# Two of five query units transposed by VectorE, and the first dense rows prepared in earlier batches

## The edit

The query units 5 and 6 are loaded in another layout (`q_runs`: four copies of the loads, each quarter of the partitions holding its own heads and 32 of the 64 dimensions, four tokens in a run), and one VectorE transpose of 32x32 blocks writes the projected operand `featT`. It stands between the reduce and the subtract of key units 3 and 4, in VectorE's turns one and two. TensorE's transposes and ScalarE's copies of these units go. In batches two to four the first key sum goes ahead of the projection of unit 2; the projection in the first query unit is cut in two around a transpose of the features; the exponentials of the next batch's first key unit are cut apart. The first dense rows are loaded and squared in the second batch and rooted and scaled in the third (the last third of them in the fourth). Their first transpose moves one unit ahead. At the end of the dense layer VectorE splits two of four pieces of the first expert's weights ahead of its last rows.

```diff
+                q_runs = sb(actx, "q_runs", [P, BY_VECTOR, HH, P // SQ * D])
+                q_nat = sb(actx, "q_nat", [P, NJ - BY_VECTOR, H, D])
...
                 def load_q(eng, b, j):
                     s, n = tiles[j]
+                    if j < BY_VECTOR:
+                        run = n // SQ * D
+                        for quad in range(P // SQ):
+                            r, c = divmod(quad, D // SQ)
+                            rows_of = q[bass.ds(b, 1), slice(r, H, 2), s:s + n, :].rearrange("b h (t x) d -> t (b h) (x d)", t=SQ)
+                            eng.dma_start(q_runs[quad * SQ:(quad + 1) * SQ, j, :, 0:run - c * SQ], rows_of[:, :, c * SQ:run]).then_inc(q_in[j], 16)
+                        return
...
+                def by_vector(u):
+                    return NJ <= u < NJ + BY_VECTOR
...
# TensorE, a unit
                                 sum_kv(b, j)
                                 project(b, u + 2)
-                                transpose_raw(b, u + 4)
+                                continue
+                            if u == 0:
+                                sum_kv(b, j)
+                                later(project, u + 2)
+                                later(transpose_raw, u + 4)
                                 continue
                             if u < NJ:
                                 later(project, u + 2)
                                 sum_kv(b, j)
-                                later(transpose_raw, u + 4)
+                                if not by_vector(u + 4):
+                                    later(transpose_raw, u + 4)
                                 continue
                             if u == NJ:
+                                project(b, u + 2, range(0, 2))
+                                later(transpose_raw, u + 4)
+                                transpose_phi(b, j, 0)
+                                project(b, u + 2, range(2, HH))
+                                transpose_phi(b, j, 1)
+                            else:
+                                for g in range(groups(u)):
+                                    transpose_phi(b, j, g)
                                 later(project, u + 2)
-                            for g in range(groups(u)):
-                                transpose_phi(b, j, g)
-                            if u > NJ:
-                                later(project, u + 2)
-                            later(transpose_raw, u + 4)
+                                later(transpose_raw, u + 4)
+                            if following is None and u == NU - 3:
+
+                                pe.wait_ge(t_evac, B * (NU - BY_VECTOR))
+                                transpose_x(0, 0)
...
# ScalarE, a unit
                             if u == NJ - 1:
+                                if b == 2:
+                                    root_rows(nc, act, rows, 0)
                                 keep_kv(b)
+                            if u == NU - 1:
+                                later(falling_exp, NU)
                             if u >= NJ:
                                 for g in range(groups(u)):
                                     evac_phi(b, j, g)
+                            if not by_vector(u + 4):
+                                later(evac_raw, u + 4)
                             if u == NU - 1:
-                                later(exps, NU)
-                            later(evac_raw, u + 4)
-                            if following is None and u == NJ:
-                                root_rows(nc, act, rows, 0)
+                                later(rising_exp, NU)
+                            if following is None and u == NU - 3:
+                                act.wait_ge(small_in, 32)
+                                act.wait_ge(wsplit, 4 * KT)
+                                evac_x(0, 0)
...
# VectorE
+                    def turn_q(b, u):
+                        j = u - NJ
+                        dve.wait_ge(q_in[j], q_run_arrivals(b))
+
+                        dve.wait_ge(p_done, (b * NU + u - 1) * 2)
+                        nc.vector.transpose(featT[:, u % 2].rearrange("p h (t x) -> p h x t", t=SQ),
+                                            q_runs[:, j].rearrange("p h (x d) -> p h x d", d=D)[:, :, :, 0:SQ]).then_inc(q_turned, 1)
+
                     def shift(b, u):
                         largest(b, u)
+                        if by_vector(u + 2):
+                            turn_q(b, u + 2)
                         subtract(b, u)
...
-                            if following is None and u == NJ - 1:
-
-                                dve.wait_ge(wsplit, 4 * KT)
-                                square_rows(nc, dve, rows, 0, stage[:, 0, 0:DM])
-                            if following is None and u == NJ + 1:
-                                scale_rows(nc, dve, rows, 0)
+                            if b == 1 and u == NJ + 2:
+                                square_rows(nc, dve, rows, 0, squares[:, :], range(0, 2))
+                            if b == 1 and u == NJ + 3:
+                                square_rows(nc, dve, rows, 0, squares[:, :], range(2, TB))
+                            if b == 2 and u == NJ + 2:
+                                invert_roots(nc, dve, rows, 0)
+                                scale_row(nc, dve, rows, 0)
+                            if b == 2 and u == NJ + 3:
+                                scale_row(nc, dve, rows, 1)
+                            if following is None and u == NJ + 2:
+                                scale_row(nc, dve, rows, 2)
...
         evac_row(0, 0)
+        split1(0, range(0, 2))
         last_rows()
-        split1(0)
+        split1(0, range(2, PIECES))
```

More of the change, by code:

```diff
@@ L136, in attention_moe_program @@
                 k_nat = sb(actx, "k_nat", [P, NJ, H, D])
-                q_nat = sb(actx, "q_nat", [P, NJ, H, D])
                 v_one = sb(actx, "v_one", [P, NJ, H, DV])
@@ L149, in attention_moe_program @@
                 zero_row = sb(actx, "zero_row", [4, ROW // 4])
+                SQ = 32
+                BY_VECTOR = 2
+                q_runs = sb(actx, "q_runs", [P, BY_VECTOR, HH, P // SQ * D])
+                q_nat = sb(actx, "q_nat", [P, NJ - BY_VECTOR, H, D])
+                squares = sb(actx, "squares", [P, DM])
                 psT = ps(actx, "psT")
@@ L162, in attention_moe_program @@
                 t_evac = sem("t_evac")
+                q_turned = sem("q_turned")
                 p_done = sem("p_done")
@@ L244, in load_q, with q_run_arrivals, nth_raw @@
                     s, n = tiles[j]
+                    if j < BY_VECTOR:
[5 more added lines that the diff above has]
+                        return
                     if j == TAIL:
                         for a in range(HALVES):
-                            eng.dma_start(q_nat[a * n:(a + 1) * n, j, 0:HH],
+                            eng.dma_start(q_nat[a * n:(a + 1) * n, j - BY_VECTOR, 0:HH],
                                           q[bass.ds(b, 1), a * HH:(a + 1) * HH, s:s + n, :].rearrange("b h s d -> s (b h) d")).then_inc(q_in[j], 16)
                         return
-                    eng.dma_start(q_nat[:, j], q[bass.ds(b, 1), :, s:s + n, :].rearrange("b h s d -> s (b h) d")).then_inc(q_in[j], 16)
+                    eng.dma_start(q_nat[:, j - BY_VECTOR], q[bass.ds(b, 1), :, s:s + n, :].rearrange("b h s d -> s (b h) d")).then_inc(q_in[j], 16)
+                def q_run_arrivals(b):
+                    return (b + 1) * 16 * (P // SQ)
+                def by_vector(u):
+                    return NJ <= u < NJ + BY_VECTOR
+                def nth_raw(b, u):
+                    return b * (NU - BY_VECTOR) + (u if u < NJ else u - BY_VECTOR)
                 def attention_sync(sp):
@@ L282, in batch @@
                                 load_v(sp, following, j)
-                        if following is None:
+                        if b == 1:
                             for jj in range(NJ):
@@ L288, in batch @@
                             if following is not None:
-                                sp.wait_ge(t_done, b * NU + NJ + j + 1)
+                                sp.wait_ge(*((q_turned, b * BY_VECTOR + j + 1) if j < BY_VECTOR else (t_done, nth_raw(b, NJ + j) + 1)))
                                 load_q(sp, following, j)
@@ L336, in attention_gpsimd @@
                             pool.dma_start(stage[:, n % 2, :], pieces[n + 2][0]).then_inc(stage_in[n % 2], 16)
+                    pool.wait_ge(wsplit, 4 * KT)
                 def attention_tensor(pe, transpose_x):
@@ L344, in transpose_raw @@
                         j = u % NJ
-                        src, arrived = (k_nat, k_in) if u < NJ else (q_nat, q_in)
+                        src, arrived = (k_nat[:, j], k_in) if u < NJ else (q_nat[:, j - BY_VECTOR], q_in)
                         pe.wait_ge(arrived[j], arrivals(j, b))
@@ L350, in transpose_raw, with project @@
```

(88 more changed lines are left out.)

## The computation

```python
def phi(x):                                        # x: q or k
    proj = np.einsum('bhsd,df->bhsf', x, w_phi)    # 64 -> 128 features
    proj = proj - np.max(np.abs(proj), axis=-1, keepdims=True)
    return np.concatenate([np.exp(proj), np.exp(-proj)], axis=-1)
q_p, k_p = (phi(q), phi(k))
kv = np.einsum('bhsf,bhsd->bhfd', k_p, v)
z = np.sum(k_p, axis=2)
num = np.einsum('bhsf,bhfd->bhsd', q_p, kv)
den = np.einsum('bhsf,bhf->bhs', q_p, z)[..., None] + 1e-06
x = num / den                                      # as rows [2304, 512]
...
rms = np.sqrt(np.mean(x * x, axis=-1, keepdims=True) + 1e-06)
xn = x / rms * rms_g
g = xn @ w_gate
out = (g / (1.0 + np.exp(-g)) * (xn @ w_val)) @ w_out   # then the experts
```

## Baseline

| | |
|---|---|
| time, median of 3 runs | 900.01 us (899.37 to 900.21) |
| the profiled execution | 898.63 us, its span 896.9 us |
| TensorE matmuls, busy | 877.3 us (98%), 7524 instructions |
| VectorE, busy | 456.1 us (51%), 1123 instructions |
| ScalarE, busy | 325.8 us (36%), 535 instructions |
| GpSimd, busy | 127.0 us (14%), 168 instructions |

### Profiler output for the unedited kernel

One profiled execution on the slowest core, in us unless ns is written; L12 is line 12 of the kernel. 1 busy time (PEld: TensorE's weight loads), 2 busy tenths in 40 slices (PEclk: granted clock), 3 DMA queues, 4 the chain that ended last, 5 costly groups with the idle time before them and its releaser, 6 DMA issues. The chain is left out here.

```text
span 896.9 us, 21375 instructions
## 1 busy us (share of the span) xinstructions
PE 877.3 (98%) x7524; PEld 779.7 (87%) x7525; DVE 456.1 (51%) x1123; ACT 325.8 (36%) x535; POOL 127.0 (14%) x168
## 2 busy tenths in 40 slices
PE   8999999899999999999999999999999999999997
PEld 6888888799999999999999999999778888888885
DVE  5676777643446426445542734554564424445521
ACT  5565665532331421232233133221533323345421
POOL 0038820000000100000010010001122122222112
PEclk9999999999999999999999999999999999999999
DMA  9778851232100200200020020000614314543311
GB/s 163 172 172 229 221 134 44 79 109 80 59 1 1 71 0 0 70 0 0 0 71 0 0 70 0 1 6 32 224 49 165 119 41 153 208 148 128 129 40 47
DMA packets 87404, 72.57 MB, mean 81 GB/s; under 512 B 66075, under 2 KB 66847, under 8 KB 87336
## 3 DMA queue, kind: packets, MB, share of 16 engines
q1 hardware_dynamic: 82120, 54.79, 21.3%
q0 software_dynamic: 5216, 16.84, 5.8%
HBM read 126.52 MB, written 14.82 MB: 158 GB/s over the span
## 5 line engine op out<-in xcount | busy, mean ns | idle before, releaser
L1340 ACT ACTIVATE silu<-psG 128x384 f32<-128x384 f32 x72 | 35.4, 492 | 259.5 <-PE psV L1108 259.5
L1487 DVE TENSOR_TENSOR hid<-psV,silu 128x384 f32<-128x384 f32 x72 | 40.1, 557 | 175.6 <-ACT silu L1340 175.6
L1108 PE MATMUL psG<-xT_hi,first_chunks 128*128 128x384 f32 x576 | 124.8, 338 | 0.0
L1108 PEld LDWEIGHTS psG<-xT_hi,first_chunks 128*128 128x128 f32 x576 | 103.0, 188 | 4.9
L1108 PE MATMUL psV<-xT_hi,last_chunks 128*128 128x384 f32 x432 | 98.8, 337 | 0.0
L1124 PE MATMUL psO<-wo_hi,hT_hi 128*128 128x512 f32 x216 | 85.3, 395 | 0.4 <-issue 0.4
L1124 PE MATMUL psO<-wo_hi,hT_lo 128*128 128x512 f32 x216 | 85.3, 395 | 0.0
L1124 PE MATMUL psO<-wo_lo,hT_hi 128*128 128x512 f32 x216 | 84.7, 392 | 0.0
L1019 POOL DMA_INDIRECT token_list<-token_i,slot_i x18 | 17.6, 976 | 434.4 <-DVE slot_i L1539 430.7
L1108 PEld LDWEIGHTS psV<-xT_hi,last_chunks 128*128 128x128 f32 x432 | 77.9, 188 | 0.0
L1489 DVE TENSOR_TENSOR hT_lo<-hid,hT_hi 128x384 fp32r<-128x384 f32 x72 | 40.3, 559 | 51.4 <-ACT hT_hi L1347 51.4
(11 more groups left out here) (250 smaller groups left out, 1677.0 us busy)
## 6 DMA issues: line engine op xcount, KB each, us to landing
raw_weights<-in_moe_w_dram SPq DMA_DIRECT2D x42, 2048.0 KB
routed_rows<-x SPq DMA_DIRECT2D x6, 774.0 KB, 4.2
row_tile<-attn_rows SPq DMA_DIRECT2D x6, 768.0 KB, 5.6
k_nat<-in_k_dram SPq DMA_DIRECT2D x16, 256.0 KB, 4.8
v_one<-in_v_dram SPq DMA_DIRECT2D x16, 256.0 KB, 5.3
q_nat<-in_q_dram SPq DMA_DIRECT2D x16, 256.0 KB, 4.4
attn_rows<-x_out SPq DMA_DIRECT2D x16, 256.0 KB, 2.2
stage<-in_moe_w_gate_dram POOLq DMA_DIRECT2D x8, 384.0 KB, 4.4
```

The lines of the kernel that those rows point to most:

```text
L1108: mm = nc.tensor.matmul(bank[:, 0:BLK], w[k][:, f * P:(f + 1) * P], x[:, k, :], start=(n == 0), stop=(n == PARTS * KT - 1))
L1340: nc.scalar.activation(silu[:, f % 2, :], psG[f % 2][:, 0:BLK], ACT.Silu).then_inc(silu_done, 1)
L1487: nc.vector.tensor_tensor(hid[:, f % 2, :], psV[f % 2][:, 0:BLK], silu[:, f % 2, :], ALU.mult).then_inc(hid_done, 1)
```

## Measured

The kernel needs nearly the same time, 0.17% more.

The changed kernel takes 901.94 us (median of 20 runs, 899.49 to 905.08) beside 900.35 us for the kernel before (20 runs, 899.03 to 902.88): ratio 1.0017, interval 1.0010 to 1.0024. It is slower by 0.17%, where 0.4% faster was forecast. The profiled execution lies further off than the medians do (span 900.7 beside 896.9 us), so what follows is the anatomy of one execution; the verdicts rest on the ratios.

A forecast was written before the change was run, and what follows sets the result against it. TensorE was taken to bound the attention stage. Keys +0.5, first query units -1.4, last batch -1.8, earlier row transpose -0.4, moved root +0.3: about -2.8, rounded up to -3.2 us, giving 896.8 us, range 892.5 to 899.4.

The forecast's parts named there:

- the first row transpose: Before the dense layer: the first row transpose, moved one unit earlier on TensorE, was to save 0.4 us.
- The last batch's other gains: Last batch's query units: two waits near 1.0 us, behind square root table loads and row scaling, were to go, saving 1.8 us.
- the split projection: Each batch's first query unit: waits near 0.6 us for turned features shortened by about 0.4; 1.4 us over four batches.
- one term of 0.3 us: Earlier batches: the square root moved there was to cost 0.3 us.
- The key units: Attention's key units: TensorE waits some 1.1 us in batches two to four, nearly all of 1.18 saved; sum +0.5 us.
- The transpose was sized at 0.65 us: Chain of key unit 3: VectorE's transpose was to take about 0.65 us, between 0.4 and 0.7, like a pass over 128x512.

## Review

### Why the prediction was wrong

The forecast was 896.8 us, 0.4% faster; 901.94 us was measured, 0.17% slower. Numbers of single waits are from the profiled execution of each kernel.

**Main cause: a row transpose moved ahead of what it waits for.** The forecast counted the first row transpose, which TensorE now does one unit earlier, as a gain of 0.4 us, and put the wait that this move can make at nothing. That is the step that failed: it never asked when the rows are ready. VectorE scales their last third at 167.14 us, behind the reduce and subtract of the last query tile (unit 9), and TensorE waits 2.01 us for it, ahead of numerators that could have run. Then it was granted half the clock for some 3.4 us (0.50 of full speed from 169 us on; 64 numerators took 3.21 in place of 2.09 us), 1.55 us more. With that one scaling moved to a gap in VectorE's work some eleven microseconds earlier, and nothing else changed, the ratio to the kernel before went from 1.0017 to 0.9983 (0.9970 to 0.9997), about 3.1 us, the dense layer began 3.71 us earlier, and wait and half clock were gone. In the profiled executions both kernels with the late scaling had the wait and the lowered clock there; none of the four experiments without it had. Over all executions the mean granted clock was 0.9960 in the changed kernel (20 runs) and 0.9975 with the scaling moved (12 runs). That one scaling is some 3 of the 5 us between forecast and measurement; with it moved the time is 899.07 us, still about 2 us short of the forecast.

**The last batch's other gains: waits right, sum somewhat high.** The forecast gave 1.8 us for taking the square root's tables and the row scaling out of the last batch, 0.4 for the earlier row transpose and 0.35 for the split projection there, 2.55 in all. Measured without the late scaling: from the last batch's tail sum (that of its last key tile) to the dense layer 21.46 in place of 23.39 us, 1.93 us less. The two waits of 1.02 and 1.11 us that the 1.8 stood for are gone. How the shortfall of 0.6 divides among the three is not shown.

**Missed: the second batch was already full, of transfers and of GpSimd's work.** The forecast had one term of 0.3 us for row work moved to earlier batches, and none for DMA or GpSimd. The load of the first rows now falls in the second batch, beside 6.3 MB of dense weights that GpSimd splits there, and the query loads are wider. The stretch from the second batch's tail sum to the third's grew by 2.62 us. Two causes can be told apart.

The first is the wider query loads. TensorE had holes of 1.13 and 1.17 us in the midst of a group of matmuls. With the VectorE transposes and their loads alone put into the kernel before, no row work moved, there were four holes of 0.42 to 1.01 us and a stretch of 43.66 us; the kernel before, with the same weights and the same splitting, has none of them. GpSimd stood idle, waiting for weights, during the first hole of the changed kernel, so it isn't GpSimd that stops TensorE there. With weights and splitting a batch later the stretch took 40.96 us, beside 40.56 before the change and 43.58 for the same kernel with early weights. So holes come where the wider loads meet the weights. That it is TensorE's instructions that come late is a reading: the holes fall where the program has no wait; no run shows it by itself.

The second is VectorE's row work beside GpSimd's splitting. In the profiled executions six sums of squares of these rows ran beside an instruction of the splitting; they took 1.04 to 2.18 us and each ended 0.54 to 0.56 us behind that instruction, while those with GpSimd idle took 0.68 or 0.69. With all reordering kept and the VectorE transposes left out, two waits of TensorE for a divide behind such squares came to 2.91 us and the stretch to 45.06, at a DMA share from 71 to 98 us no higher than before the change (0.74 beside 0.77). That the squares wait for GpSimd is read from this order in time; no run moved the splitting without its loads.

**The key units: mechanism right, sizes off.** The forecast expected the saved 1.18 us a batch to be eaten by waits for the exponentials, because the first key sum was put ahead of a projection and the VectorE transpose stands in unit 3's chain. The waits came: 0.75 us ahead of unit 2's sum and about 0.2 us ahead of unit 3's in two of the three later batches, 0.99 us ahead of unit 3's in the first. Two things the forecast left out. The projection's own wait of 1.01 us in each later batch, which the new order takes away, was given no term; 0.55 us of it comes back ahead of the first key sum. And the 0.75 us is not the length of the VectorE transpose: with all reordering kept and the transposes left on TensorE the same wait is 0.17 us, so nearly all the 0.59 us that TensorE saves before that sum turns into waiting. The transpose was sized at 0.65 us, like a pass over 128x512; it measured 1.11. The second stretch shows what it is worth (one batch's query units and the next one's keys): with the transpose alone 39.74 us beside 40.57, 0.83 us; with the reordering alone 40.28; with both 40.01. So on top of the reordering the transpose saved 0.27 us of 1.18. With it behind the subtract instead of ahead, the wait of 0.99 us in the first batch and the 0.2 us in the others went, and the ratio, with the row scaling moved in both, fell from 0.9983 to 0.9956 (0.9943 to 0.9970).

The Trainium skill, page "Vector Engine (DVE) Microarchitecture Reference", section 3.8, says that the array in front of VectorE sustains one element per cycle and lane in a transpose. The trace does not bear this out for this one: 1.11 us for 512 float32 elements per lane, written with a stride of four, beside 0.68 us for a subtract of as many; the measurement decides. Whether the element type or the stride makes the difference no run shows.

**The split projection: step wrong.** The forecast gave 0.35 us for each batch's first query unit, because the first group of features would be turned earlier. It was: the numerators began 2.74 us after the projection in the first batch, in place of 2.96. But the second group then came later and the 64 numerators took 2.25 in place of 2.09 us, so that the next unit began 4.92 us after the projection in place of 4.97: 0.05 us.

**What stays open.** The profiled pair differs by 3.8 us, the medians by 1.6, so the parts above are of one execution, and their weights in the typical one are not known; the kernel with the early scaling alone ranged from 896.19 to 902.52 us in 12 runs. No run moved the weights' loads without GpSimd's splitting of them, and no run left out the row load alone. The mean granted clock of single runs lies between 0.994 and 1.00 over these kernels, that before the change among them, so the clock falls in many executions; where it falls outside the profiled one is not recorded.

### What to carry to other kernels

When work of the bottleneck engine is moved ahead, move what it waits for first, and look up in the trace when the other engine's queue, in its order, gets there; a late instruction of 0.48 us cost some 3 us here, part of it through the clock. Before a load is moved into an earlier stage, read that stage's DMA share: at 0.77 the wider query loads already made holes in TensorE's work. Look up, too, which GpSimd instructions run beside the VectorE work that is moved. And a helper engine's instruction belongs behind the one that the bottleneck waits for next, if its own result is needed later.

### What was not expected of the hardware

- A pause of TensorE of 2.0 us, ended by three short transposes, was followed by about 3.4 us at a granted clock of 0.50, in two kernels. It does not follow on every pause: a hole of 2.18 and a wait of 2.54 us in the second batch left the clock at 1.00, and the same pair of waits of 1.17 and 0.98 us in the first batch was followed by half clock in one kernel and by full clock in another. The Trainium skill, page "TensorE: Matmul & The Clock Gate", Part 1, names the two levels of 1.2 and 2.4 GHz and ties the lower one to idleness; the level of 0.50 agrees.
- With a DMA share of 0.86 from 71 to 98 us, TensorE stood still in the midst of a group of matmuls for 1.13 and 1.17 us, where the program has no wait and its operands were there.
- A sum of squares on VectorE that ran beside a cast or subtract of GpSimd took up to 2.18 us in place of 0.69 and ended 0.54 to 0.56 us behind that instruction, in six of six cases.
- A float32 transpose of 32x32 blocks on VectorE took 1.11 us for 128x512, 1.6 times the subtract of the same size.
